# Routing steps in another VectorE form, low parts moved off GpSimd, and dummy products between expert 0's two tiles

**Profiler page.** The page is one execution under the profiler, slowest core; times in us unless marked ns, Lnnn a source line. Parts: engine busy times, 40 slices in busy tenths (PEclk is TensorE's granted clock), DMA queues, the critical chain, the costliest instruction groups (busy, mean ns, idle before and its releaser), DMA issues.

```text
span 281.5 us, 5366 instructions
## 1 busy us (share of the span) xinstructions
PE 254.4 (90%) x2109; PEld 218.2 (77%) x2109; DVE 171.4 (61%) x358; ACT 107.6 (38%) x176; POOL 83.6 (30%) x72
## 2 busy tenths in 40 slices
PE   8799998959398698599999999999999999999990
PEld 2587887847387597599799889879879979989970
DVE  0345767867758984577467477395575756747311
ACT  2122424304344411634535345264364462634200
POOL 3555268560754140050023121310402402102111
PEclk9999999968869979979999999999999999999998
DMA  6999789930941753943554926828648565400010
GB/s 226 402 411 383 299 293 302 365 112 19 299 191 46 279 190 112 377 173 92 236 178 180 359 88 253 314 87 327 219 162 297 163 257 173 186 2 37 8 41 7
DMA packets 16666, 57.34 MB, mean 204 GB/s; under 512 B 2511, under 2 KB 2767, under 8 KB 16640
## 3 DMA queue, kind: packets, MB, share of 16 engines
q1 hardware_dynamic: 13248, 47.24, 46.3%
q0 software_dynamic: 3392, 9.74, 9.7%
HBM read 51.56 MB, written 6.82 MB: 207 GB/s over the span
## 4 chain that ended last, share of the span: by engine, by line
PE 74%; DVE 13%; DMA 5%; issue 3%; ACT 2%; POOL 1%; SPq 1%; POOLq 0%; DVEq 0%; ACTq 0%
PE ps L1212 27%; PE ps L1241 26%; PE ps L1208 5%; PE ps L1074 4%; DMA qkv_sb<-qkv 3%; DVE w_lo L665 3%; PE ps L1185 2%; PE ps L1111 2%; PE ps L1086 2%; DVE keep_and_code L698 2%; PE ps L1063 2%; PE ps L1096 1%; DMA x_sorted<-x_rows_sb,slot 1%; PE ps L1237 1%; DVE h_summed L888 1%
## 5 line engine op out<-in xcount | busy, mean ns | idle before, releaser
L665 DVE TENSOR_TENSOR w_lo<-w_raw,w_hi 128x1024 fp32r<-128x1024 f32 x62 | 75.8, 1235 | 9.5 <-ACT w_hi L540 9.2
L1212 PE MATMUL ps<-xT_split,w_hi 128*128 128x208 f32 (+3 forms) x448 | 77.1, 278 | 2.8 <-DVE xT_split L880 2.8
L1241 PE MATMUL ps<-w_hi,hT_split 128*128 128x512 f32 (+3 forms) x224 | 73.2, 397 | 0.5 <-DVE hT_split L896 0.5
L1212 PEld LDWEIGHTS ps<-xT_split,w_hi 128*128 128x128 f32 x448 | 69.8, 195 | 3.7 <-DVE xT_split L880 3.1
L540 ACT CAST w_hi<-w_raw 128x1024 fp32r<-128x1024 f32 x64 | 65.3, 1047 | 0.0
L434 POOL DMA_INDIRECT out<-y_rows,scatter_idx x16 | 20.8, 1301 | 145.6 <-DVE y_rows L921 138.4
L1212 PE MATMUL ps<-xT_split,w_lo 128*128 128x208 f32 (+3 forms) x224 | 62.3, 278 | 0.0
L1241 PEld LDWEIGHTS ps<-w_hi,hT_split 128*128 128x128 f32 (+3 forms) x224 | 39.8, 177 | 12.4 <-DVE hT_split L896 0.9
L1241 PE MATMUL ps<-w_lo,hT_split 128*128 128x512 f32 (+3 forms) x112 | 44.2, 394 | 0.0
L1212 PEld LDWEIGHTS ps<-xT_split,w_lo 128*128 128x128 f32 x224 | 43.7, 195 | 0.0
L562 ACT ACTIVATE hT_split<-ps 128x416 fp32r<-128x416 f32 (+3 forms) x28 | 13.8, 495 | 37.1 <-PE ps L1212 37.1
(11 more groups left out here) (151 smaller groups left out, 295.2 us busy)
## 6 DMA issues: line engine op xcount, KB each, us to landing
w_raw<-w SPq DMA_DIRECT2D x64, 512.0 KB, 5.7
qkv_sb<-qkv SPq DMA_DIRECT2D x24, 512.0 KB, 7.1
c_attn_sb<-c_attn SPq DMA_DIRECT2D x1, 512.0 KB, 5.7
c_attn_sb<-c_attn SPq DMA_DIRECT2D x1, 292.0 KB, 6.8
out<-y_rows,scatter_idx POOLq DMA_INDIRECT x16, 3.2
x_sorted<-x_rows_sb,slot POOLq DMA_INDIRECT x12, 3.9
x_gathered<-x_sorted,gather_idx_sorted POOLq DMA_INDIRECT x12, 6.1
c_route_sb<-c_route SPq DMA_DIRECT2D x1, 185.0 KB, 9.7
```

What stands on the lines that cost most here:

```text
L665: V.tensor_tensor(w_lo[s % 2][:, half, at], raw[s % 2][:, half, at], w_hi[s % 2][:, half, at].bitcast(fp32), ALU.subtract).then_inc(w_rdy, 1)
L1212: last = MM(h_ps(u, i)[:, b, 0:n], w[par][:, 0, cols_], xs[:, u % 2, k, x, 0:n], start=(k == 0 and w is w_hi and x == 0), stop=(k == KD - ...
L1241: last = MM(d_banks[t][0:n, :], hT[:, k, x, at], w[par][:, 1, cols_], start=(k == 0 and w is w_hi and x == 0), stop=(k == KF - 1 and x == 1))
```

**Old kernel.**

| what | value |
|---|---|
| time, median of 3 runs | 284.45 us (282.97 to 285.75) |
| the profiled execution's own time | 283.34 us |
| its span | 281.5 us |
| TensorE matmul busy | 254.4 us (90%) |
| VectorE busy | 171.4 us (61%) |
| ScalarE busy | 107.6 us (38%) |
| GpSimd busy | 83.6 us (30%) |
| mean granted TensorE clock | 0.961 of full speed |
| granted clock, 24 to 68 us | 0.92 |
| granted clock, 77 to 85 us | 0.68 |
| granted clock, 118 to 131 us | 0.87 |
| granted clock, 131 to 177 us | 1.00 |

**Reference program.**

```python
# q, k, v: (2, 8, 768, 64); x: (2, 768, 512); 8 experts; w1: (8, 512, 1024); w2: (8, 1024, 512)
state = gamma[None, :, None, None] * state + np.einsum('bhd,bhe->bhde', k[:, :, t], v[:, :, t])
y[:, :, t] = scale * np.einsum('bhd,bhde->bhe', q[:, :, t], state)
...
logits = np.einsum('bsd,de->bse', x, w_gate)
local_gate = 1.0 / (1.0 + np.exp(-np.einsum('bsd,de->bse', x, w_local).squeeze(-1)))
...
fresh_e = int(np.argmax(logits[b, s]))
e = fresh_e if s == 0 or local_gate[b, s] < 0.5 else prev_e
p = np.exp(logits[b, s] - logits[b, s].max()); p /= p.sum() + 1e-09
out[b, s] = p[e] * (np.maximum(x[b, s] @ w1[e], 0.0) @ w2[e])
```

**Modification.** Some VectorE steps of routing (fresh, the keep flag, the code, the guarded sum) are rewritten as operations that have an operand repeated along the last axis, or as reductions. The two low parts of expert 0's second weight that GpSimd made are made by VectorE, between the steps of unit 0. The column and rank products of a group come later in TensorE's order, route_c comes behind masked, and route_b behind state; the low parts of the first weight are made at chunks 4, 5, 7 and 10. After unit 0's down products stand 16 dummy products of 512 columns. Unit 1's down products come behind the transposes of unit 2's tokens.

```diff
-SPLIT_AT = (4, 7, 9, 10)
+SPLIT_AT = (4, 5, 7, 10)
-POOL_PIECES = ((0, 1, 0), (0, 1, 1))
...
             scatter_x(g - 2, GROUPS[g - 2])
-            w_low(0, 1, 0)
             scatter_x(g - 1, GROUPS[g - 1])
-            w_low(0, 1, 1)
             scatter_x(g, GROUPS[g])
...
-                if any(m % NC == 0 for m in ms):
-                    k.did(V.scalar_tensor_tensor(out=fresh[:, 0:n], in0=lg[:, 0:n, NE], scalar=FRESH_BELOW,
-                                                 in1=first_tok[:, ms[0]:ms[0] + n], op0=ALU.is_le, op1=ALU.max))
-                else:
-                    k.did(V.tensor_scalar(fresh[:, 0:n], lg[:, 0:n, NE], FRESH_BELOW, None, ALU.is_le))
+                k.wait(1)
+                gate = lg[:, 0:n, NE:NE + 1].to_broadcast([P, n, 2])
+                below = fresh_at[:, ms[0]:ms[0] + n].unsqueeze(2).to_broadcast([P, n, 2])
+                k.did(V.tensor_tensor(fresh[:, 0:n, :], gate, below, ALU.is_le))
...
-                k.wait(3)
-                k.did(V.tensor_scalar(tin[:, 0:n, 0], fresh[:, 0:n], -1.0, 1.0, ALU.mult, ALU.add))
+                k.did(V.tensor_tensor(tin[:, 0:n, 0:2], gate, below, ALU.is_gt))
...
-                k.did(V.tensor_reduce(fe[:, 0:n], cand[:, 0:n, :], AX.X, ALU.min))
+                k.did(V.tensor_tensor(fe[:, 0:n, :], cand[:, 0:n, :],
+                                      fresh[:, 0:n, 0:1].to_broadcast([P, n, NE]), ALU.mult))
                 k.wait(8)
-                k.did(V.tensor_tensor(tin[:, 0:n, 32], fe[:, 0:n], fresh[:, 0:n], ALU.mult))
+                with nc.allow_low_precision(reason="whole numbers below 256"):
+                    k.did(V.tensor_reduce(tin[:, 0:n, 32], fe[:, 0:n, :], AX.X, ALU.min))
...
-                k.did(V.tensor_scalar(sumg[:, 0:n], sume[:, 0:n], 1e-9, None, ALU.add))
+                k.did(V.tensor_tensor(sumg[:, 0:n, :], sume[:, 0:n].unsqueeze(2).to_broadcast([P, n, 2]),
+                                      eps[:, :].unsqueeze(1).to_broadcast([P, n, 2]), ALU.add))
...
             for m in range(NX):
+                if m + 1 < NX:
+                    masked(m + 1)
                 for g, ms in enumerate(GROUPS):
                     if ms[-1] + 3 == m:
                         route_c(g)
-                if m + 1 < NX:
-                    masked(m + 1)
...
-                for g, ms in enumerate(GROUPS):
-                    if ms[-1] + 2 == m:
-                        route_b(g)
                 if m in SPLIT_AT:
                     w_low(0, 0, SPLIT_AT.index(m))
                 if m % NC < NC - 1:
                     state(m)
+                for g, ms in enumerate(GROUPS):
+                    if ms[-1] + 2 == m:
+                        route_b(g)
...
             h_low(0, 0)
             h_sum(0, 1)
+            w_low(0, 1, 0)
             h_low(0, 1)
+            h_sum(0, 2)
+            w_low(0, 1, 1)
+            h_low(0, 2)
+            h_sum(0, 3)
             w_low(0, 1, 2)
-            h_sum(0, 2)
-            h_low(0, 2)
+            h_low(0, 3)
             w_low(0, 1, 3)
-            h_sum(0, 3)
-            h_low(0, 3)
             sort_a()
...
                 for g, ms in enumerate(GROUPS):
+                    if ms[-1] + 3 == m:
+                        cols(g)
+                if m > 0:
+                    rows_and_logits(m - 1)
+                if m % NC > 0:
+                    from_state(m)
+                for g, ms in enumerate(GROUPS):
                     if ms[-1] + 2 == m:
                         codes(g)
-                if m > 0:
-                    rows_and_logits(m - 1)
+                if m % NC < NC - 1:
+                    state_products(m)
                 for g, ms in enumerate(GROUPS):
                     if ms[-1] + 3 == m:
                         rank(g)
-                if m % NC > 0:
-                    from_state(m)
-                if m % NC < NC - 1:
-                    state_products(m)
                 values(m)
-                for g, ms in enumerate(GROUPS):
-                    if ms[-1] + 2 == m:
-                        cols(g)
...
             down(0, 0)
+            keep_warm(16, 3)
             x_transpose(1, 0)
             sorted_places()
             for u in range(1, NU):
                 up(u, {(3, 1): over_ends, (6, 1): over_tiles} if u == 1 else None)
-                down(u, 0)
+                if len(UNITS[u][1]) > 1:
+                    down(u, 0)
                 if u + 1 < NU:
                     for t in range(len(UNITS[u + 1][1])):
                         x_transpose(u + 1, t)
-                if len(UNITS[u][1]) > 1:
-                    down(u, 1)
+                down(u, len(UNITS[u][1]) - 1)
```

More of the change, by code:

```diff
@@ L113, in bass_retention_moe_kernel @@
         mx = sb("logit_max", [P, GMAX])
-        fresh = sb("fresh", [P, GMAX])
+        fresh = sb("fresh", [P, GMAX, 2])
         eq = sb("is_max", [P, GMAX, NE])
         cand = sb("argmax_cand", [P, GMAX, NE])
-        fe = sb("fresh_expert", [P, GMAX])
+        fe = sb("fresh_expert_cand", [P, GMAX, NE])
         lm = sb("logit_less_max", [P, GMAX, NE])
@@ L124, in bass_retention_moe_kernel @@
         sume = sb("sum_exp", [P, GMAX])
-        sumg = sb("sum_exp_guarded", [P, GMAX])
+        sumg = sb("sum_exp_guarded", [P, GMAX, 2])
+        eps = sb("guard", [P, 1])
         rsum = sb("recip_sum_exp", [P, GMAX])
@@ L192, in bass_retention_moe_kernel @@
         token = const(NX)
-        first_tok = const(NX)
+        fresh_at = const(NX)
         tri_f = const(P)
@@ L265, in bass_retention_moe_kernel @@
         w_hi_rdy = sem("w_hi_ready")
-        w_rdy, w_rdy_pool = sem("w_split"), sem("w_split_pool")
+        w_rdy = sem("w_split")
         qk_done, y_done, u_done = sem("qk_done"), sem("y_done"), sem("u_done")
@@ L295, in downs, with split_no @@
             return sum(len(UNITS[v][1]) for v in range(u + 1))
-        def hi_no(s, half, p):
+        def split_no(s, half, p):
             return (s * 2 + half) * PIECES + p + 1
[L301 to L307, removed]
         def last_unit(s):
@@ L437, in scatter_y @@
                         bounds_check=out_limit, oob_is_err=False).then_inc(y_out[k % 2], 16)
[L439 to L443, removed]
             pool.wait_ge(dec_in, 16)
@@ L645, in _ @@
             V.memset(one[:, :], 1.0)
+            V.memset(eps[:, :], 1e-9)
             V.memset(tin[:, :, :], 0.0)
@@ L663, in w_low @@
                 at = slice(p * PIECE, (p + 1) * PIECE)
-                dve.wait_ge(w_hi_rdy, hi_no(s, half, p))
+                dve.wait_ge(w_hi_rdy, split_no(s, half, p))
                 V.tensor_tensor(w_lo[s % 2][:, half, at], raw[s % 2][:, half, at],
@@ L739, in route_d @@
                 k.wait(3)
-                k.did(V.reciprocal(rsum[:, 0:n], sumg[:, 0:n]))
+                k.did(V.reciprocal(rsum[:, 0:n], sumg[:, 0:n, 0]))
                 k.wait(5)
@@ L1186, in x_transpose @@
                 last.then_inc(xt_done, 1)
[L1188 to L1192, removed]
             def up(u, between=None):
@@ L1205, in up @@
                             if fb == 0:
-                                split_wait(s, 0, k)
+                                pe.wait_ge(w_rdy, split_no(s, 0, k))
                             for w in (w_hi, w_lo) if n <= P else ():
@@ L1232, in down @@
                         if t == 0:
-                            split_wait(s, 1, k // 2)
+                            pe.wait_ge(w_rdy, split_no(s, 1, k // 2))
                     cols_ = slice(k * DM, (k + 1) * DM)
@@ L1394, in constants @@
     bonus = np.where(e8 == 0, 65536, np.where(e8 == 1, 32768, 0)) + (NE - 1 - e8)
-    first = np.zeros((P, NX))
-    first[0, ::NC] = 1
+    fresh_at = np.full((P, NX), FRESH_BELOW)
+    fresh_at[0, ::NC] = 2.0 ** 126
     def tile_pos(s, j, rows):
@@ L1405, in constants @@
         [every(e8 - NE), pos, (BASE * e8[None, :, None] + pos[:, None, :]).reshape(P, CT),
-         np.arange(NX)[None, :] * P + t[:, None], first, t[:, None] < t[None, :],
+         np.arange(NX)[None, :] * P + t[:, None], fresh_at, t[:, None] < t[None, :],
          every(np.tile(BASE * e8, GMAX)), every(bonus), top(bonus[:, None]), every(e8), top(BASE * e8[:, None]),
```

**After the run.** Change in run time: -1.3%.

The changed kernel takes 282.58 us (median of 20 runs, 278.54 to 284.26) against 284.74 us (median of 20 runs) before. The ratio of its time to that of before is 0.9871, with a 95% interval of 0.983 to 0.9912. Ten of the changed kernel's 20 runs, the profiled one among them, were disturbed and took 282.76 to 284.26 us; the other ten have a median of 280.42 us, and the ratios here are taken over undisturbed runs. So the kernel became faster by about 1.3%, where 2.7% was forecast, and the median of all its runs lies above the forecast range (271.5 to 281.5 us). The profiled execution took 283.25 us, its span is 281.1 us against 281.5 us before. So the two traces are nearly equally long, but they differ in every stage up to the units of later experts, which run nearly without a gap in both.

The account below looks back on a forecast made before the run. TensorE waiting for chains of small VectorE steps was taken to bound about 25 to 118 us. Terms -2.7 - 2.1 - 2.5 - 1.5 + 2.5 - 1.0 + 2.5 - 2.8 = -7.6 us gave 276.8 us, range 271.5 to 281.5 us.

Parts of the forecast that it names:

- expert 1's transposes ahead of a down product: Before expert 0's second down product: transposing expert 1's tokens there hides the wait for xT_split, -2.8 us.
- attention was put down as a gain of 2.5 us: In attention: a VectorE step of 1.99 us on the chain, with TensorE at a low clock after it, -2.5 us.
- the routing steps and low parts of unit 0: Routing and unit 0: two VectorE steps -2.7 and -2.1 us; two low parts join VectorE, +2.5, filling ScalarE waits, -1.0.
- the dummy products: After unit 0's down products: sixteen cost about 3.7 us, partly filling a wait for the next gather, counted +2.5 us.
- the clock: Around expert 0's first products: slow products after a stall, at a granted clock of 0.68; about 1.5 us comes back.
- The low parts leaving GpSimd: Routing: two VectorE steps no longer last as long as GpSimd, -2.7 and -2.1 us; VectorE's queue +2.5, hidden 1.0.
- steps with a repeated operand: Routing on VectorE: such steps, like the argmax candidates, took about 0.17 us throughout, so were taken as spared GpSimd waits.

**Why the prediction was right and wrong.**

The direction was right and the size wrong. The forecast was 276.8 us, 7.6 us less than before; the kernel took 282.58 us, a ratio of 0.9871.

The main cause of the measured outcome: the change puts VectorE's scan of a routing group (route_b) behind the low part of a weight piece (w_low) and the state step, and TensorE then waits 13.0 us for the scan's rows during attention (1.3 us before). With the scan alone moved back to its old place, everything else as changed, these waits fall to 1.0 us, attention ends at 67.27 instead of 78.73 us in the traces, and the kernel takes 272.51 us, a ratio of 0.9606 (0.953 to 0.9681). Against 0.9871 (0.983 to 0.9912) that one order cost about 2.7% of the time before, some 7.5 us; the medians of all runs lie 10.1 us apart.

Step by step:

- The step that failed: of the diff's moves the prediction priced only that of expert 1's transposes ahead of a down product. The moves inside the attention loop were left at no price, and attention was put down as a gain of 2.5 us. The missing term was 11.5 us in the traces (attention's end with the scan late and with it in place), some 7.5 us by the ratios. It could have been read from the trace of before: a low part takes 1.2 us, up to 2.09 us beside GpSimd, and waits first for ScalarE's cast, which stands behind the very keep row that the scan needs.
- With the scan back in place attention ends 2.4 us earlier than before, close to the forecast 2.5 us, but this is partly luck. The forecast rested on one VectorE step of 1.99 us losing its wait; in that run the keep flag's step, with its repeated operands, took 1.26 us beside the same GpSimd operation. What is gone is TensorE's wait of 3.3 us for that group's code: in the new order other products stand ahead of the code products. How much of the 2.4 us comes from the forms and how much from the order was not separated.
- TensorE's own new order was not the cause of the loss: with it alone put back the kernel took 284.36 us, a ratio of 0.9999, with 11.0 us of these waits; so that order even saved some 1.3%. Nor was the wait for the scatter on ScalarE by itself: moved out of the keep row's way, it left 10.4 us of waits and 281.74 us.
- Behind attention the terms (the routing steps and low parts of unit 0, the dummy products, expert 1's tokens and the clock) summed to -5.1 us, and the traces show -9.3 us (48.60 to 41.18 us up to unit 2, then 12.60 to 10.70 us for its first 96 products). The direction was right and the size too small. The clock is the part that was under-priced: the granted clock was 0.89 and 0.91 in the two stretches before and 1.00 after, and only 1.5 us had been counted for that. An estimate from TensorE's busy time is 5.3 us: 37.08 us before and 37.12 us after up to unit 2, although 3.47 us of the latter are dummies, and 1.9 us in unit 2. No run changed the clock alone.
- The 2.8 us wait for expert 1's tokens went as forecast; it is no longer in the list of waits.
- The dummy products were put at 2.5 us on the path, and 3.0 us is what the traces show: without them, and with the scan in place, unit 2 begins at 105.65 instead of 108.65 us and the kernel takes 269.63 us. The granted clock of the following 20 us is 1.00 without them as well, so nothing comes back for them here.
- The low parts leaving GpSimd were put at a gain of 3.3 us net (2.7 and 2.1 us less, 2.5 more, 1.0 hidden). Put back on GpSimd, with the scan in its old place, they cost 2.5 us in the trace, and in time nothing that can be told apart (273.32 against 272.51 us).
- The reason given for part of that was wrong: steps with a repeated operand are not spared. A guarded sum with both operands repeated took 2.54 us beside a GpSimd low part of 2.41 us. The argmax step's 0.17 us, on which the reason rested, was measured with no GpSimd elementwise operation beside it, but for 0.06 us of one. What spared the code's last step was that it became a reduction (0.16 us beside a low part of 2.36 us).

**What to carry to other kernels.**

An engine runs its program in order, so an instruction moved behind another inherits all of that one's waits; before moving a short step of a chain between engines, look at what the instruction ahead of it waits for, and keep the step that another engine needs next in front. Price every reordering in a diff, not only the ones that its title speaks of. Time a kernel without its dummy products too: here the granted clock behind their place was 1.00 without them, and they cost 3.0 us.

**What the runs showed of the hardware.**

The runs show more closely than the prediction did which VectorE steps wait for a GpSimd elementwise operation. In the changed kernel, attention shows five small steps around two GpSimd operations (timeline, VectorE and GpSimd, in order of time):

```profile
39.28 1.51 POOL L392 TENSOR_TENSOR q_decayed<-qkv_sb,c_attn_sb 128x512 f32<-128x512 f32 x1 [7.34 <-PE ps L1099]
...
39.58 0.17 DVE L715 TENSOR_REDUCE sum_exp<-exp_logit 128x3 f32<-128x24 f32 x1
39.67 0.17 DVE L717 TENSOR_TENSOR rank_onehot<-ps,onehot 128x24 f32<-128x24 f32 x1
39.78 1.03 DVE L719 TENSOR_TENSOR sum_exp_guarded<-sum_exp,guard 128x6 f32<-128x6 f32 x1
...
40.74 0.16 DVE L723 TENSOR_REDUCE slot<-rank_onehot 128x3 uint32<-128x24 f32 x1
40.75 1.05 POOL L384 TENSOR_TENSOR k_decayed<-qkv_sb,c_attn_sb 128x512 f32<-128x512 f32 x1
40.83 1.01 DVE L724 TENSOR_TENSOR exp_picked<-exp_logit,onehot 128x24 f32<-128x24 f32 x1
```

The reduction (L715) and the step with an operand in PSUM (L717) pass while GpSimd works. The steps with two operands in SBUF end when the GpSimd operation ends, with plain operands (L724, 1.01 us) and with repeated ones (L719, 1.03 us) alike. The Trainium skill's page "SBUF — State Buffer", section "SBUF: two separate sides", says that a VectorE operation with two SBUF inputs and a GpSimd operation that reads SBUF exclude each other for the whole instruction. These rows agree, and they add that repeating an operand changes nothing.

Two SBUF operands are not the only case: in the kernel before, a TENSOR_SCALAR step with one (the keep flag, 128x3) took 1.26 us beside a GpSimd operation of 1.27 us, and 0.16 us in another group without one.

A large operation pays this too, and it can wait for several GpSimd operations in a row. A low part of 1.2 us took 2.03, 3.12 and 3.56 us where one, two and three of them worked beside it; each time it ended about 1.1 us after the last of them.
